# The threshold of top-32 attention from two lists of 288: the larger and the smaller of each two scores

### What is the reference?

```python
# attention: batch 4, heads 8, 576 positions, head width 64
scores = scale * np.matmul(q, k.transpose(0, 1, 3, 2))
kth = np.partition(scores, -32, axis=-1)[..., -32:-31]
scores = np.where(scores >= kth, scores, -1e9)
scores = scores - np.max(scores, axis=-1, keepdims=True)
attn = np.exp(scores)
attn = attn / (np.sum(attn, axis=-1, keepdims=True) + 1e-9)
x = np.matmul(attn, v)                     # then laid out as 2304 tokens x 512
# dense layer: w_in 512 x 2048, w_out 2048 x 512
h = x @ w_in
x = (h * np.cos(h)) @ w_out
# mixture of experts, top 1 of 8, width 1024
h = np.maximum(x[mask] @ w1[e], 0.0)
out[mask] = gate_w * sigmoid_gate * (h @ w2[e])
```

### Which lines change?

Each row of 576 scores is cut into two halves, and score n is paired with score n + 288. VectorE takes the larger of each pair (one tensor_tensor over 2 x 288). GpSimd makes the smaller as first + second - larger, on the bits as int32, in two instructions over 2 x 288. VectorE searches the 32 largest of the larger ones (14 instructions, 288 wide) and the 16 largest of the smaller ones (6 instructions, 288 wide); the 32nd of the union is the maximum, over the 17 ways to split 32, of the lesser of the two ranks' values (one tensor_tensor and one tensor_reduce over 2 x 17). On GpSimd's list `smaller(st)` stands behind `consts(st - 1)` and ahead of `denominators(st - 2)`.

```diff
--- before.py
+++ after.py
@@ -104,9 +104,22 @@
 MOE_FILLS = NF + BLOCK
 
 
-def tops_at(u, i, op):
-
-    return 14 * u + 2 * op + i + 1
+def top_order():
+
+    order = ["larger"]
+    for op in range(2 * TOPK // 8 - 1):
+        order += [("hi", i, op) for i in range(2)]
+        if op >= 4:
+            order += [("lo", i, op - 4) for i in range(2)]
+    return {key: n + 1 for n, key in enumerate(order + ["lesser", "threshold"])}
+
+
+TOP_ORDER = top_order()
+LOW = TOPK // 2
+
+
+def tops_at(u, *key):
+    return len(TOP_ORDER) * u + TOP_ORDER[key if len(key) > 1 else key[0]]
 
 
 def y_fill(t):
@@ -192,7 +205,11 @@
         QB = sb("q_T_blocks", [P, 2, HP, P], stack=att)
         VA = sb("v_rows", [P, HP, KB + 1, 2 * D], stack=att)
         SS = sb("scores", [P, 3, 2, S], stack=att)
-        WK = sb("scores_left", [P, 2, S], stack=att)
+        HI = sb("larger_scores", [P, 2, HALF], stack=att)
+        HL = sb("larger_left", [P, 2, HALF], stack=att)
+        LO = sb("smaller_scores", [P, 2, HALF], stack=att)
+        LT = sb("low_tops", [P, 2, LOW + 1], stack=att)
+        LS = sb("lesser", [P, 2, LOW + 1], stack=att)
         TOP = sb("tops", [P, 3, 2, TOPK], stack=att)
         TC = sb("top_consts", [P, 3, 2, 2], stack=att)
         EX = sb("probs", [P, 3, 2 * S], stack=att)
@@ -223,7 +240,7 @@
         R16 = R[:, 0, :, :].rearrange("p a n -> p (a n)").rearrange("p (a n) -> p a n", n=P)
 
         names = ("ld_win ld_wout ld_wg const_ready small_filled small_emptied scores_done scores_copied "
-                 "tops_done consts_done below_done masked_done exps_done den_done rden_done probs_ready probsT_done "
+                 "sums_done smaller_done tops_done consts_done below_done masked_done exps_done den_done rden_done probs_ready probsT_done "
                  "probsT_copied dense_filled dense_emptied reduced_done cos_done gated_done late_filled late_emptied "
                  "route_chain sub_ready og_ready route_exp table_ready addr_ready "
                  "table_written rows_ready ids_cleared experts_loaded xgT_filled xgT_copied "
@@ -350,12 +367,13 @@
             const(pool.iota(base[:], [[CAP, E]], base=0, channel_multiplier=0, **exact))
             const(pool.iota(pair[:, :, 0], [[P, NT]], base=0, channel_multiplier=1))
             const(pool.memset(table_init[:, :, 1], 0))
+            const(pool.memset(LT[:, :, 0:1], -NEG))
             const(pool.iota(table_init[:, :, 0], [[0, ROWS // P]], base=NOBODY, channel_multiplier=0))
             pool.wait_ge(s["const_ready"], n_const[0])
             pool.dma_start(table.rearrange("(p s) w -> p s w", p=P), table_init[:]).then_inc(s["table_written"], 16)
 
             def consts(u):
-                pool.wait_ge(s["tops_done"], tops_at(u, 1, 6))
+                pool.wait_ge(s["tops_done"], tops_at(u, "threshold"))
                 at_least(pool, s["exps_done"], 2 * (u - 2))
                 nc.gpsimd.tensor_tensor(TC[:, u % 3, :, :], TOP[:, u % 3, :, 0:TOPK:TOPK - 1],
                                         factors[:].unsqueeze(1).to_broadcast([P, 2, 2]), ALU.mult).then_inc(s["consts_done"], 1)
@@ -365,6 +383,17 @@
                 pool.wait_ge(s["below_done"], 2 * u + i + 1)
                 ex = EX[:, u % 3, i * S:(i + 1) * S]
                 nc.gpsimd.tensor_tensor(ex, SS[:, u % 3, i, :], ex, ALU.subtract).then_inc(s["masked_done"], 1)
+
+            def smaller(u):
+                pool.wait_ge(s["scores_copied"], u + 1)
+                first, second = (SS[:, u % 3, :, g * HALF:(g + 1) * HALF].bitcast(I32) for g in range(2))
+                if u >= 1:
+                    pool.wait_ge(s["tops_done"], tops_at(u - 1, "lo", 1, 2))
+                nc.gpsimd.tensor_tensor(LO[:].bitcast(I32), first, second, ALU.add).then_inc(s["sums_done"], 1)
+                pool.wait_ge(s["sums_done"], u + 1)
+                pool.wait_ge(s["tops_done"], tops_at(u, "larger"))
+                nc.gpsimd.tensor_tensor(LO[:].bitcast(I32), LO[:].bitcast(I32), HI[:].bitcast(I32),
+                                        ALU.subtract).then_inc(s["smaller_done"], 1)
 
             def denominators(u):
                 pool.wait_ge(s["exps_done"], 2 * u + 2)
@@ -390,6 +419,8 @@
             for st in range(LOOP):
                 if 0 <= st - 1 < NS:
                     consts(st - 1)
+                if st < NS:
+                    smaller(st)
                 if 0 <= st - 2 < NS:
                     denominators(st - 2)
                 if 0 <= st - 1 < NS:
@@ -652,21 +683,40 @@
         def _(dve):
             V = nc.vector
 
-            def top_op(u, i, op):
-
-                rnd = op // 2
-                top = TOP[:, u % 3, i, rnd * 8:rnd * 8 + 8]
-                src = SS[:, u % 3, i, :] if op < 2 else WK[:, i, :]
+            def larger(u):
+                dve.wait_ge(s["scores_copied"], u + 1)
+                at_least(dve, s["smaller_done"], u)
+                V.tensor_tensor(HI[:], SS[:, u % 3, :, 0:HALF], SS[:, u % 3, :, HALF:S], ALU.max).then_inc(s["tops_done"], 1)
+
+            def high_op(u, i, op):
+                top = TOP[:, u % 3, i, op // 2 * 8:op // 2 * 8 + 8]
                 if op == 0:
-                    if i == 0:
-                        dve.wait_ge(s["scores_copied"], u + 1)
+                    dve.wait_ge(s["tops_done"], tops_at(u, "larger"))
                     at_least(dve, s["consts_done"], u - 2)
                 else:
-                    dve.wait_ge(s["tops_done"], tops_at(u, i, op - 1))
+                    dve.wait_ge(s["tops_done"], tops_at(u, "hi", i, op - 1))
+                src = HI[:, i, :] if op < 2 else HL[:, i, :]
                 if op % 2 == 0:
                     V.max(top, src).then_inc(s["tops_done"], 1)
                 else:
-                    V.match_replace(WK[:, i, :], top, src, NEG).then_inc(s["tops_done"], 1)
+                    V.match_replace(HL[:, i, :], top, src, NEG).then_inc(s["tops_done"], 1)
+
+            def low_op(u, i, op):
+                top = LT[:, i, 1 + op // 2 * 8:9 + op // 2 * 8]
+                if op == 0:
+                    dve.wait_ge(s["smaller_done"], u + 1)
+                else:
+                    dve.wait_ge(s["tops_done"], tops_at(u, "lo", i, op - 1))
+                if op % 2 == 0:
+                    V.max(top, LO[:, i, :]).then_inc(s["tops_done"], 1)
+                else:
+                    V.match_replace(LO[:, i, :], top, LO[:, i, :], NEG).then_inc(s["tops_done"], 1)
+
+            def thresholds(u):
+                dve.wait_ge(s["tops_done"], tops_at(u, "lo", 1, 2))
+                V.tensor_tensor(LS[:], TOP[:, u % 3, :, TOPK - 1:LOW - 2:-1], LT[:], ALU.min).then_inc(s["tops_done"], 1)
+                dve.wait_ge(s["tops_done"], tops_at(u, "lesser"))
+                V.tensor_reduce(TOP[:, u % 3, :, TOPK - 1], LS[:], AX.X, ALU.max).then_inc(s["tops_done"], 1)
 
             def reciprocals(u):
                 dve.wait_ge(s["den_done"], u + 1)
@@ -689,17 +739,24 @@
                 for m, j in block_at(st):
                     if j == 2:
                         reduce_h(m, 0, 0)
+                if st < NS:
+                    larger(st)
                 for op in range(7):
                     for i in range(2):
                         if st < NS:
-                            top_op(st, i, op)
+                            high_op(st, i, op)
                         if op == 2 and i == 1 and 0 <= st - 2 < NS:
                             reciprocals(st - 2)
+                    if op >= 4 and st < NS:
+                        for i in range(2):
+                            low_op(st, i, op - 4)
                     for m, j in block_at(st):
                         if j == 2 and op == 0:
                             reduce_h(m, 0, 1)
                         if j == 4 and op < 2:
                             reduce_h(m, 1, op)
+                if st < NS:
+                    thresholds(st)
 
             chain = [0]
 
```

### Where does the old version spend its time?

How to read it: one execution, slowest core, us unless ns; L and a number is a source line. 1 busy time by engine, 2 the same in 40 slices (tenths; PEclk the granted TensorE clock), 3 DMA queues, 4 the chain that set the end, 5 groups by cost and what they waited for, 6 DMA issues and landing times. The chain is left out here.

```text
span 1308.9 us, 17489 instructions
## 1 busy us (share of the span) xinstructions
PE 1211.9 (93%) x5746; PEld 776.0 (59%) x5747; DVE 843.3 (64%) x1690; ACT 620.6 (47%) x1032; POOL 556.2 (42%) x622
## 2 busy tenths in 40 slices
PE   2658999999999999999999998994999999999996
PEld 1436758758668578587686585772444444444443
DVE  7999998898999999989989997062111111111110
ACT  3455775776776857757757767240011111111110
POOL 2444664664654846646636557036111111111120
PEclk9977999999999999999999999997899999999998
DMA  9000011000011000010100000030441534340000
GB/s 354 13 9 17 10 49 40 26 9 17 19 38 49 19 25 18 9 37 21 57 17 10 17 1 1 17 135 19 157 154 36 182 135 156 136 163 32 23 6 0
DMA packets 31625, 73.02 MB, mean 56 GB/s; under 512 B 5658, under 2 KB 5658, under 8 KB 31040
## 3 DMA queue, kind: packets, MB, share of 16 engines
q1 hardware_dynamic: 25984, 62.43, 13.5%
q0 software_dynamic: 5568, 9.65, 2.3%
HBM read 64.55 MB, written 11.45 MB: 58 GB/s over the span
## 5 line engine op out<-in xcount | busy, mean ns | idle before, releaser
L667 DVE MAX8 tops<-scores_left 128x8 f32<-128x576 f32 x432 | 304.3, 745 | 0.0
L367 POOL TENSOR_TENSOR probs<-scores,probs 128x576 f32<-128x576 f32 x144 | 217.0, 1530 | 65.4 <-ACT probs L478 64.9
L921 PE MATMUL dense_banks<-weights,h_T 128*128 128x512 f32 x512 | 234.8, 602 | 10.4 <-POOL h_T L387 10.4
L910 PE MATMUL dense_banks<-x_T,weights 128*128 128x256 f32 x1024 | 234.9, 382 | 0.0
L669 DVE MATCH_REPLACE8 scores_left<-tops,scores_left 128x576 f32<-128x576 f32 x288 | 211.4, 740 | 0.0
L910 PEld LDWEIGHTS dense_banks<-x_T,weights 128*128 128x128 f32 x1024 | 190.1, 190 | 34.8 <-issue 11.1
L1038 PE MATMUL score_banks<-weights,x_gathered_T 128*128 x400 | 183.0, 601 | 1.0 <-DVE x_gathered_T L815 1.0
L1057 PE MATMUL dense_banks<-weights,expert_h_T 128*128 x400 | 183.8, 592 | 0.0
L921 PEld LDWEIGHTS dense_banks<-weights,h_T 128*128 128x128 f32 x512 | 93.0, 191 | 114.4 <-issue 95.1
L820 DVE COPY expert_h_T<-dense_banks 128x512 f32<-128x512 f32 x25 | 17.3, 692 | 186.3 <-PE dense_banks L1048 186.3
L667 DVE MAX8 tops<-scores 128x8 f32<-128x576 f32 x144 | 101.4, 745 | 46.0 <-ACT scores L492 45.9
(11 more groups left out here) (149 smaller groups left out, 1439.2 us busy)
## 6 DMA issues: line engine op xcount, KB each, us to landing
weights<-in_moe_w SPq DMA_DIRECT2D x16, 2048.0 KB, 10.9
k_T<-in_k_T SPq DMA_DIRECT2D x16, 320.0 KB, 3.2
v_rows<-in_v_blocks SPq DMA_DIRECT2D x16, 320.0 KB, 3.4
y_rows<-y_rows_sb SPq DMA_DIRECT2D x18, 256.0 KB, 2.0
q_T<-in_q_tiles SPq DMA_DIRECT2D x16, 256.0 KB, 3.0
weights<-in_moe_w_in SPq DMA_DIRECT2D x1, 4096.0 KB, 17.2
weights<-in_moe_w_out SPq DMA_DIRECT2D x1, 4096.0 KB, 24.6
q_T_blocks<-in_q_mixed SPq DMA_DIRECT2D x2, 512.0 KB, 3.9
```

Of the source, the lines that this page charges most:

```text
L367: nc.gpsimd.tensor_tensor(ex, SS[:, u % 3, i, :], ex, ALU.subtract).then_inc(s["masked_done"], 1)
L667: V.max(top, src).then_inc(s["tops_done"], 1)
L910: last = MM(HO[:, f % 2, 0:BT], win[:, kd, f * P:(f + 1) * P], XT[:, m % 2, kd, :], start=kd == 0, stop=kd == KD - 1)
L921: last = MM(HO[:, t, :], HS[:, f, t * P:(t + 1) * P], wout[:, f, :], start=f == 0, stop=f == NF - 1)
```

### What were the times without the change?

| what | value |
|---|---|
| time, median of 3 runs | 1309.82 us (1308.8 to 1309.82) |
| the profiled execution's own time, and its span | 1311.28 us, 1308.9 us |
| busy over the span: PE, DVE, ACT, POOL | 1211.9, 843.3, 620.6, 556.2 us |
| 40 to 100 us (steps, no dense block yet): PE, DVE, POOL busy | 37.3, 60.0, 29.1 of 60 us |
| 150 to 750 us (steps with dense blocks): PE, DVE, POOL busy | 590.7, 567.6, 351.8 of 600 us |
| DVE waits for ACT's copy of the scores, 150 to 750 us | 32.4 us in 23 waits |
| POOL waits for DVE's tops, 150 to 750 us | 131.8 us in 40 waits |

### Did it help?

Run time went up by 3.2%.

| | before | after |
|---|---|---|
| median | 1309.82 us (1308.8 to 1311.57, 4 runs) | 1351.75 us (1349.38 to 1353.54, 4 runs) |
| ratio, 95% interval | | 1.0318 (1.0296 to 1.0339) |
| profiled execution's span | 1308.9 us | 1351.9 us |
| first product of dense block 0 starts (TensorE's timeline) | 115.12 us | 115.52 us |
| from the first product of block 3 to that of block 4 | 89.13 us | 95.24 us |

The kernel is 42 us slower. The three last rows say where: the start costs 0.4 us, and the stretch of the dense blocks from there to the last second product costs 41.4 us (719.18 against 677.75), 6.1 us in a typical block of eight steps. The rest, to the end of the span, differs by 1.2 us.

What follows compares the result with a forecast made beforehand. VectorE was taken to bound the first eleven steps and TensorE the stretch from about 120 to 800 us. Start zero plus about 3 us per block, times eight, made 24 us slower: 1334 us, 1306 to 1356 in 8 of 10.

Steps and rivals of the forecast that it cites:

- VectorE's step shrinks by 0.5 us: In the eleven start steps, VectorE's list falls from 9.70 to 9.2 us per step, some 6 us over the start.
- the 8.1 us of the sum: Forecast time of VectorE's 20 search operations in a step, at an estimated 0.40 us each for 288 columns.
- The reciprocals stall up to 1 us: In the start, reciprocals wait for GpSimd's sum and difference, up to 1 us; start's net zero, give or take 5 us.
- The step that failed: The reciprocals' stall of up to 1 us was set only against the start's gain, with no term in the blocks.
- a faster VectorE was said to buy nothing there by itself: From about 120 to 800 us TensorE sets the pace, 590.7 of 600 us busy, so VectorE's gain counts nothing alone.
- The first set of gates stops TensorE for 2.5 us: In each block, gates move back by 2.9 us of passes less VectorE's 0.5, stopping TensorE about 2.5 us.
- the block loses about 3 us: Gate delays, the second set coming 2 to 4 us later in all, cost about 3 us per block, times eight.
- TensorE has no slack to win it back between: In the steps between gate sets, TensorE cannot recover the delay, so about 3 us per block stays.
- The rival of 1303 us: VectorE running further ahead absorbs the gates' delay, no reciprocal stall, start keeps 6 us; faster by over 0.2%: chance 0.18.
- It blamed the passes for standing ahead of the gates: In gate steps, GpSimd's two passes, some 2.9 us, stand ahead of gates that are already just in time.

### Why it is slower, and where the prediction held

The prediction was 1334 us, in a range of 1306 to 1356; measured were 1351.75 us, near the upper end. The direction was right and so was the carrier, GpSimd's two passes (the sum and the difference that make the smaller scores). The size was not: 24 us of loss were forecast and 42 measured.

The main cause, in three measured steps. VectorE's shorter search alone makes the kernel 1304.6 us, 5.9 us faster than the 1310.5 us of the kernel before in the same series. The two passes on GpSimd, with the denominators kept ahead of them, bring it to 1327.5 us, 22.9 us more. Their place ahead of the denominators adds 24.2 us, to 1351.75. So of the 47 us that the passes cost, slightly less than half comes from their length, and slightly more than half from their place ahead of the denominators. What this place adds is a stall on VectorE: the reciprocals stand in the middle of its search and waited 41.7 us for the denominators from 150 to 750 us, and 2.6 us with the denominators put first.

A part of both reaches the time through TensorE's clock. In the change TensorE stands 2.3 to 3.6 us before the second set of gates of a block; behind this wait the granted clock was 0.50 for 3.4 us, and that cost 1.7 us in each of the eight blocks. In the profiled executions it fell so in one of the eight blocks of the kernel before, in all eight of the change, and in two with the denominators put first. As an estimate, seven more falls of 1.7 us make 12 of the 42 us, and six of them, 10 us, belong to the 24 us of the place.

Point by point:

- *VectorE's step shrinks by 0.5 us.* Held: a step of the start takes 9.96 us in the change, of which 0.81 is a stall, so 9.15 against 9.70. A search operation of 288 columns is recorded at 0.445 us and follows the last at 0.37 (MAX8) or 0.43 us (MATCH_REPLACE8 with its load); 0.40 was estimated. (Twenty times 0.40 is 8.0 and not the 8.1 us of the sum, which changes nothing.)
- *The reciprocals stall up to 1 us and take back what the start (the eleven steps ahead of the first dense block) gains.* Held: the stall was 0.80 to 0.82 us in each step of the start, and the start ended 0.4 us later.
- *The step that failed: the stall was counted in the eleven steps of the start only*, because in the blocks TensorE sets the pace and a faster VectorE was said to buy nothing there by itself. With the denominators put ahead of the passes the kernel took 1327.5 us, 24.2 us less, and only 3.4 us of that were in the start; a typical block went from 95.24 to 91.69 us, 1.7 of these 3.55 us by the clock that no longer fell. VectorE was busy 567.6 of 600 us in the blocks before, and its tops release GpSimd's list, which ends in the gates. TensorE's high busy share hid that it waited 1.52 us at a block's second set of gates, and that this wait hangs on VectorE too: with the shorter search alone it was 1.04 us, and a block took 88.05 us against 89.13, against the claim.
- *The first set of gates stops TensorE for 2.5 us, and the block loses about 3 us.* The stop was 1.6 us. The block lost 6.1 us in the change and 2.6 us with the denominators put first (91.69 against 89.13 us). The second is the arrangement that the sum described, for it left the stall in the blocks out, so the price of the passes was sized well. The sum also had no term for the clock, 1.7 us of the 6.1.
- *TensorE has no slack to win it back between.* Held: from its first product behind the second set of gates to the next block TensorE takes 21.51 us in the kernel before and 23.21 us in the changed one. It wins nothing back; the 1.7 us between them are the products at the lower clock.
- *The rival of 1303 us, in which the stall does not come and the gates' delay is absorbed.* The delay was not absorbed in any kernel that was run. Even one pass, without the stall, costs 14.0 us over none.

What the prediction thought of the place was also too narrow. It blamed the passes for standing ahead of the gates. Added to the kernel before with their output unused, they cost as much behind the gates (1338.5 us) as ahead of them (1336.5 us). Behind the gates they delay the constants, in one block ScalarE stands 5.56 us before its marks, and TensorE waits 4.12 us for the copy behind them.

A part that stays open: with the smaller scores made by VectorE the kernel took 1324.5 us, 14 us over the kernel before, though GpSimd had no passes. VectorE has one operation of 0.75 us more per step than with the search alone (1304.6 us), and a block without a fall of the clock took 90.83 us in place of 88.05. VectorE's length, and tensor operations of the two engines that hold each other up, are both possible causes; no run separated them.

### What carries over to other kernels?

When work moves to an engine with spare time, lay its list out for its fullest step, not for the average: GpSimd was 59% busy in the blocks, and its gate steps had no room for one pass of 1.4 us. Ask which small instruction behind the new work another engine waits for in the middle of its own list; here an instruction of 0.2 us on the wrong side of two passes was worth 24 us. An engine that is idle 5% of a stretch is not off the path when its result releases the list that the busiest engine waits for. And when a group of products gets longer behind a wait, read the granted clock and the length of one weight load before you blame the engine that feeds it.

### What did the runs show of the hardware?

GpSimd's tensor operations and those of VectorE with tensor inputs hold each other up. VectorE's maximum of two halves (128x576) took 0.75 us alone and 1.65 us beside GpSimd's gates; its operation of 34 elements took 0.19 us alone and 1.16 us there. GpSimd's difference took 1.41 us alone and 3.34 us beside VectorE's reduction of 128x2048. MAX8 and MATCH_REPLACE8 were not stretched: their mean was 0.745 and 0.740 us before, and 0.746 and 0.742 with the passes added. The Trainium skill, page "SBUF — State Buffer", section "SBUF: two separate sides", says that VectorE and GpSimd share a pair of ports that one instruction holds to its end, and that a VectorE operation with two SBUF inputs takes part in this. The rows above agree with it: the VectorE operations with two inputs were stretched beside GpSimd, and the searches, which read one, were not.

TensorE's clock fell behind some waits and not behind others. In the change the granted clock went to 0.50 for 3.4 us behind waits of 2.27 to 3.55 us. In the kernel with one pass it did so in two blocks behind a wait of 2.05 us, and did not in three behind 2.06. In the kernel before with the passes added ahead of the denominators it did not behind 3.30 or 3.31 us in three blocks. So the wait before it does not settle alone whether the clock falls. What a fall costs is plain: 91.53 us for a block against 89.86 in the same kernel, 1.7 us.

The integer sum and difference cost GpSimd what a float subtraction of the same size does, 1.41 us.

The start is held by more than VectorE. With VectorE's shorter search alone, TensorE's steps there take 10.00 us while its clock is at the lower level, though VectorE has idle time. TensorE's waits in that start:

```profile
58.59 0.80 PE L954 MATMUL small_banks<-probs_T,v_rows 128*128 128x128 f32 x2 [1.68 <-ACT probs_T L530]
68.59 0.80 PE L954 MATMUL small_banks<-probs_T,v_rows 128*128 128x128 f32 x2 [1.68 <-ACT probs_T L530]
```

and the same stretch in numbers (the length, then PE, PEld, DVE, ACT, POOL busy, granted clock, DMA share, GB/s):

```profile
60.00:80.00 20.00, 14.21 (x74) 10.09 (x72) 18.14 (x65) 10.48 (x18) 9.27 (x13) 0.50 0.05 14
```

The granted clock is 0.50, the level of 1.2 GHz, the eight score products of a step take 2.29 us (1.24 us in the blocks), and VectorE is idle 1.9 of 20 us. TensorE had been busy only 13.2 of the 20 us before. In the step before, 49.58 to 58.59 us, the turn took 9.01 us. The shorter search won 3.1 us in the start and not the 6 us of the estimate. The column does not always tell: in the kernel with one pass it stands at 1.00 from 60 to 80 us while the score products take 2.29 us and the steps 10.00 us as here. The durations are the surer sign.
